# A fused attention, gated and token/channel mixer on one core: channel stage in blocks of 384 tokens, its operands made in the token stage

### What is the reference?

```python
# 1 attention with rotary positions
attn = softmax(scale * rot(q) @ rot(k).T) @ v          # (4, 8, 576, 64) -> x (4, 576, 512)
# 2 gated channel mix
x_prev = shift x by one token
xk = mu_k * x + (1 - mu_k) * x_prev ; xr = mu_r * x + (1 - mu_r) * x_prev
k = relu(xk @ w_k) ; v = k * k @ w_v ; x = sigmoid(xr @ w_r) * v
# 3 token and channel mixing: d_tok = 256, d_ch = 1536
xt = x.transpose(0, 2, 1)
h = np.maximum(xt @ w_tok1, 0.0) @ w_tok2
u = x + h.transpose(0, 2, 1)
h2 = np.maximum(u @ w_ch1, 0.0) @ w_ch2
return u + h2
```

### Which lines change?

The channel mix no longer goes by batch: the 2304 tokens are cut into six blocks of 384, two of which make a group (3 groups), and the hidden channels into three parts instead of two. That gives 9 steps, with 7 up and 7 down products each, of 384 columns and with two instead of three tiles of hidden channels. The layout of `xT` changes so that a block can cross a batch's end. GpSimd and ScalarE make all 21 operands in a ring of three buffers, beginning during the token stage; all are stored and each step, the first too, loads its operands into a ring of five. `up` has PSUM banks 0 to 3 and `down` 4 to 7, each with a copy buffer of its own. The token loops are written out, the first transposes of the token stage stand between the last gated products, `xs` (a copy of a batch) is gone, the 64-row matmul gets full rows with the lower half of the weight set to zero, and the first two channel products stand inside the last token batch. In the last part sums go to `y`, and output tiles have 128 rows. The core of the diff:

```diff
     PRODUCTS = 7
-    PARTS = 2
+    BLK = 384
+    SEG = BLK // 2
+    GROUPS = B * S // (2 * BLK)
+    PARTS = 3
     FP = CH // (PARTS * 2 * P)
     KP = KD // 2
     WIDE = FP * KP * P
-    STEPS = PARTS * B
+    STEPS = PARTS * GROUPS
+    KEEPS = GROUPS * PRODUCTS
+    TILES = B * S // P
+    PER = TILES // GROUPS
+    assert GROUPS * 2 * BLK == B * S and FP == 2 and PER == 6 and BLK % P == 0
     OPERAND = [0, 2, 4, 5, 1, 3, 6]
-    U_RING, H_RING = 4, 3
+    U_PREP, U_RING, H_RING = 3, 5, 3
...
-        u_t1, staged_0 = u_combined("u_t1")
+        u_prep = [r(f"u_prep{n}", [P, 2, KP, BLK], F32R) for n in range(U_PREP)]
+        u_t1, u_t2, u_t3 = (r(f"u_t{n}", [P, KP, BLK]) for n in (1, 2, 3))
+        u_op = [r(f"u_op{n}", [P, 2, KP, BLK], F32R) for n in range(2)]
+        r = Region(2 * FLOAT * PRODUCTS * 2 * WIDE, W_END)
+        y = [r(f"y{i}", [P, KD, 2 * BLK]) for i in range(2)]
...
+        def x_column(token):
+
+            return token + token // S + 1
+
+        def in_pairs(x):
+
+            return x.rearrange("p t (s c) -> p t s c", s=2)
+
+        def x_block(n, k):
+
+            at = x_column(n * BLK)
+            step = x_column(n * BLK + SEG) - at
+            return in_pairs(x_rows[:, KP * k:KP * (k + 1), at:at + 2 * step])[:, :, :, 0:SEG]
+
+        def y_block(j, half, k):
+
+            return in_pairs(y[j % 2][:, KP * k:KP * (k + 1), half * BLK:(half + 1) * BLK])
+
...
-        def up_bank(i, q):
-
-            return FP if (q in (2, 3, 4)) != (i == 0) else 0
-
-        def down_bank(j, q):
-            return FP if (q not in (2, 3, 4)) != (j == STEPS - 1) else 0
-
...
+        def up_bank(q):
+
+            return 2 if q in (2, 3, 4) else 0
+
+        def down_bank(q):
+            return 6 if q in (2, 3, 4) else 4
+
...
+        def x_bank(b, n):
+
+            return psum[:, n % (2 if b else FULL), :]
+
+        def ring(n, size):
+
+            return n % size, n // size
...
+        def batches_added(s):
+
+            return 4 + 2 * KD * (((s + 1) * 2 * BLK + S - 1) // S)
...
-            def load_u(i, q):
-                n, use = u_use(i, q)
-                up_used(sp, i, q)
-                sp.wait_ge(u_op_kept[n], PRODUCTS * B // U_RING * 16)
-                sp.dma_start(u_op[n][:, :, :, :].rearrange("p a t n -> p a (t n)").bitcast(F32), u_kept[i - B, q, :, :, :]).then_inc(u_op_in[n], 16)
+            def keep_u(n):
+                i, use = ring(n, U_PREP)
+                sp.wait_ge(u_lo_ready, n + 1)
+                sp.dma_start(u_kept[n // PRODUCTS, n % PRODUCTS, :, :, :], u_prep[i][:, :, :, :].rearrange("p a t n -> p a (t n)").bitcast(F32)).then_inc(u_op_kept[i], 16)
+
+            def load_u(n):
+                i, use = ring(n, U_RING)
+                kept, times = ring(n % KEEPS, U_PREP)
+                if n >= U_RING:
+                    sp.wait_ge(up_product, (n - U_RING + 1) * FP)
+                sp.wait_ge(u_op_kept[kept], 16 * (times + 1))
+                sp.dma_start(u_op[i][:, :, :, :].rearrange("p a t n -> p a (t n)").bitcast(F32), u_kept[n % KEEPS // PRODUCTS, n % PRODUCTS, :, :, :]).then_inc(u_op_in[i], 16)
...
-            for m in range(6 * (B - 2), 6 * B):
+            for n in range(PRODUCTS):
+                keep_u(n)
+                if 0 < n <= U_RING:
+                    load_u(n - 1)
+            for n in range(U_RING, STEPS * PRODUCTS):
+                if n + 2 < KEEPS:
+                    keep_u(n + 2)
+                q, i = ring(n - U_RING, PRODUCTS)
+                if q == 0 and i > GROUPS and i % GROUPS == 1:
+                    for x in range(PRODUCTS):
+                        sp.wait_ge(down_product, ((i - 2) * PRODUCTS + x + 1) * KP)
+                        load_down_w(i // GROUPS, x)
+                load_u(n)
+                if i % GROUPS == GROUPS - 1 and i + 1 < STEPS:
+                    load_up_w(i // GROUPS + 1, q)
+            for m in range(TILES):
                 store_out(m)
             for n in range(3):
-                sp.wait_ge(stored[n], 16 * 2 * B)
...
+            pool.wait_ge(w_lo, N_W)
+            g.memset(wt1_lo[0:TAIL, FULL, :].bitcast(F32), 0.0).then_inc(tail_zeroed, 1)
 
...
-                        pool.wait_ge(u_lo_ready, PRODUCTS * (b + 1))
+                    if j < GROUPS:
+                        pool.wait_ge(u_lo_ready, PRODUCTS * (s + 1))
                     else:
-                        pool.wait_ge(out12, j - B + 1)
-                x = x_part(b, *((0, 1), (1, 1), (1, 0))[n])
-                g.tensor_tensor(x, x, first[:, 0:KP, :], ALU.add).then_inc(first_added, 1)
...
+            for s in range(GROUPS):
+                rest_u(s, 0)
+                combine_u(s, 1)
+                rest_u(s, 1)
+                combine_u(s, 2)
+                rest_u(s, 2)
+                combine_u(s, 3)
+                rest_u(s, 3)
+                combine_u(s, 4)
+                for q in range(4, PRODUCTS):
+                    rest_u(s, q)
+            for j in range(STEPS):
+                for n in range(3):
...
                     ins.then_inc(v_ready, 1)
+                    if turning and d == 0:
+                        pe.wait_ge(r_exp, KD * (CHUNKS + 1))
+                        pe.wait_ge(x_gated, KD * 3)
+                        for n in range(FULL):
+                            turn_x(0, n)
+                if turning:
+                    turn_x(0, FULL)
...
+            def turn_x(b, n):
+
+                at = column(b, 0, 0) + 1 + min(n * P, S - P)
+                if b:
+                    pe.wait_ge(xn_lo_ready, b * NT + max(n - 1, 0))
+                elif n == FULL:
+                    pe.wait_ge(xn_lo_ready, 1)
+                for a in range(KD):
+                    ins = t.transpose(x_bank(b, n)[:, a * P:(a + 1) * P], xT[:, column(0, 0, a) + at:column(0, 0, a) + at + P], ident[:, :])
+                ins.then_inc(xn_turned, 1)
...
-                        pe.wait_ge(xs_ready, b)
-                    x = [xs[:, a, at:at + P] for a in range(KD)]
-                pe.wait_ge(xn_lo_ready, b * NT + (n + 1))
-                for a in range(KD):
-                    ins = t.transpose(psum[:, n % 2, a * P:(a + 1) * P], x[a], ident[:, :])
-                ins.then_inc(xn_turned, 1)
+            gated(CHUNKS - 1, turning=True)
+
...
                     for n in range(FULL):
                         if f == 0:
-                            pe.wait_ge(xn_lo_ready, b * NT + (n + 3))
+                            pe.wait_ge(xn_lo_ready, b * NT + (n + 1 if b else FULL))
                         three(dst, (wt1_hi[:, n, cols(f)], wt1_lo[:, n, cols(f)], xn_hi[:, n, :], xn_lo[:, n, :]), n == 0, False)
                     if f == 0:
-                        pe.wait_ge(xn_lo_ready, b * NT + (NT + 2))
+                        pe.wait_ge(xn_lo_ready, b * NT + NT)
                     t.matmul(dst, wt1_hi[:, FULL, cols(f)], xn_hi[:, FULL, :], start=False, stop=False)
-                    t.matmul(dst, wt1_lo[TAIL:P, FULL, cols(f)], xn_hi[TAIL:P, FULL, :], start=False, stop=True).then_inc(h1_ready, 1)
+                    t.matmul(dst, wt1_lo[:, FULL, cols(f)], xn_hi[:, FULL, :], start=False, stop=True).then_inc(h1_ready, 1)
 
...
-            pe.wait_ge(r_exp, KD * (CHUNKS + 1))
-            pe.wait_ge(x_gated, KD * 3)
-            for n in range(NT):
-                turn_x(0, n)
-            pe.wait_ge(w_lo, N_W)
-            with pe.Fori(0, B - 1) as b:
-                token(b, True)
-            token(B - 1, False)
...
+            def up(i, q, turning=False):
+                n, use = ring(i * PRODUCTS + q, U_RING)
+                bank = up_bank(q)
+                pe.wait_ge(up_w_in[q], 16 * (i // GROUPS + 1))
+                pe.wait_ge(u_op_in[n], 16 * (use + 1))
+                if q == 0:
+                    if i:
+                        pe.wait_ge(c12_ready, i)
                     else:
-                        pe.wait_ge(u_op_in[n], 16 * (use - PRODUCTS * B // U_RING + 1))
-                    if q == 0 and i == 1:
-                        pe.wait_ge(c21_ready, 1)
-                    if q == 0 and i > 1:
-                        pe.wait_ge(out21, i - 1)
-                    if q == 2 and i == 1:
-                        pe.wait_ge(c12_ready, 1)
-                    if q == 2 and i > 1:
-                        pe.wait_ge(out12, i - 1)
...
-            def down(j, turning=False):
-                part = j // B
...
+            def down(j, q, turning=False):
...
+                pe.wait_ge(down_w_in[q], 16 * (j // GROUPS + 1))
+                pe.wait_ge(h_lo_ready, j * PRODUCTS + q + 1)
+                if q == 0:
+                    if j:
+                        pe.wait_ge(out12, j)
+                    else:
+                        pe.wait_ge(u_added, 2 * KD * B + 4)
+                if q == 2:
+                    if j:
+                        pe.wait_ge(out21, j)
+                    if j == STEPS - 2:
+                        pe.wait_ge(out_staged, PER)
```

(113 more changed lines are left out.)

433 lines of the change are left out of this document (160 added, 273 removed).

### What did one profiled run look like?

The page is one execution under the profiler, slowest core; times in us unless marked ns, Lnnn a source line. Parts: engine busy times, 40 slices in busy tenths (PEclk is TensorE's granted clock), DMA queues, the critical chain, the costliest instruction groups (busy, mean ns, idle before and its releaser), DMA issues.

```text
span 978.0 us, 19070 instructions
## 1 busy us (share of the span) xinstructions
PE 940.7 (96%) x6720; PEld 888.2 (91%) x6720; DVE 758.2 (78%) x1260; ACT 557.8 (57%) x1276; POOL 529.6 (54%) x575
## 2 busy tenths in 40 slices
PE   4999999999999989999999999999989999999998
PEld 3888888888888879899999999787989999999998
DVE  5888888888888869999999986354486775675675
ACT  3999999999999963544444453333334332323334
POOL 6787787787787426777777730012585540221122
PEclk9999999999999989999999999999999999999999
DMA  4233323332222102554554430552342286937303
GB/s 109 61 84 80 84 73 80 106 85 58 63 52 61 36 13 74 146 149 142 161 147 146 143 106 0 230 221 97 136 179 98 98 330 219 308 105 218 99 24 97
DMA packets 140778, 115.36 MB, mean 118 GB/s; under 512 B 66944, under 2 KB 123296, under 8 KB 140704
## 3 DMA queue, kind: packets, MB, share of 16 engines
q1 hardware_dynamic: 140416, 114.09, 37.0%
q10 hardware_dynamic: 288, 0.33, 0.1%
HBM read 71.05 MB, written 43.34 MB: 117 GB/s over the span
## 4 chain that ended last, share of the span: by engine, by line
PE 73%; ACT 16%; issue 5%; DVE 5%; DMA 0%; SPq 0%; DVEq 0%; ACTq 0%
PE psum L920 18%; PE psum L921 18%; PE psum L922 18%; ACT probs L1194 5%; PE psum L908 5%; PE psum L888 4%; PE psum L870 4%; ACT pT_hi L1207 3%; ACT pT_whole L1207 3%; PE psum L902 3%; ACT qT L1177 2%; PE psum L859 2%; ACT o_lo L1214 2%; PE psum L1008 1%; PE psum L1155 1%
## 5 line engine op out<-in xcount | busy, mean ns | idle before, releaser
L888 PE MATMUL psum<-ident,probs 128*128 128x128 f32 x800 | 121.5, 277 | 5.3 <-ACT pT_whole L1207 5.3
L1464 DVE TENSOR_REDUCE neg_max<-psum 128x1 f32<-128x576 f32 (+1 forms) x160 | 119.8, 749 | 6.4 <-PE psum L870 4.9
L1194 ACT ACTIVATE probs<-psum,neg_max 128x576 f32<-128x576 f32 (+1 forms) x160 | 118.1, 738 | 6.3 <-DVE neg_max L1464 4.7
L813 POOL TENSOR_TENSOR xT<-xT,first 128x576 f32<-128x576 f32 x24 | 46.1, 1947 | 139.1 <-ACT first L1392 139.1
L888 PEld LDWEIGHTS psum<-ident,probs 128*128 128x128 f32 x800 | 96.1, 142 | 18.8 <-ACT pT_whole L1207 12.1
L870 PE MATMUL psum<-kT_hi,qT 128*128 128x288 f32 x320 | 102.2, 334 | 2.0 <-DVE kT_lo L1448 1.4
L920 PE MATMUL psum<-u_op,up_w 128*128 128x288 f32 x336 | 100.2, 298 | 3.9 <-DVE c L1656 1.8
L920 PE MATMUL psum<-h_op,down_w 128*128 128x288 f32 x336 | 99.6, 297 | 1.5 <-DVE xT L1704 1.5
L921 PE MATMUL psum<-h_op,down_w 128*128 128x288 f32 x336 | 99.6, 297 | 0.0
L921 PE MATMUL psum<-u_op,up_w 128*128 128x288 f32 x336 | 99.1, 295 | 0.0
L922 PE MATMUL psum<-u_op,up_w 128*128 128x288 f32 x336 | 98.9, 294 | 0.0
(11 more groups left out here) (165 smaller groups left out, 3019.4 us busy)
## 6 DMA issues: line engine op xcount, KB each, us to landing
u_kept<-u_op SPq DMA_DIRECT2D x28, 576.0 KB, 2.7
u_op<-u_kept SPq DMA_DIRECT2D x28, 576.0 KB, 4.7
up_w<-up_w_kept SPq DMA_DIRECT2D x14, 768.0 KB, 9.3
down_w<-down_w_kept SPq DMA_DIRECT2D x14, 768.0 KB, 9.8
raw_piece<-in_moe_w_ch_dram SPq DMA_DIRECT2D x96, 64.0 KB, 2.5
up_w_kept<-piece_hi SPq DMA_DIRECT2D x12, 448.0 KB, 2.8
up_w_kept<-piece_lo SPq DMA_DIRECT2D x12, 448.0 KB, 3.7
down_w_kept<-piece_hi SPq DMA_DIRECT2D x12, 448.0 KB, 2.8
```

Of the source, the lines that this page charges most:

```text
L813: g.tensor_tensor(x, x, first[:, 0:KP, :], ALU.add).then_inc(first_added, 1)
L888: ins = t.transpose(bank[:, at:at + P], probs[i][:, tile, at_key:at_key + P], ident[:, :])
L1194: a.activation(probs[i][0:m, tile, :].rearrange("p (x n) -> p x n", x=2), score_banks[(NT * kk + tile) % 2][0:m, :, 0:HALF], ACT.Exp, bias ...
L1464: d_.tensor_reduce(neg_max[0:m, at:at + 1], score_banks[at][0:m, :, 0:HALF], AX.XY, ALU.max, negate=True).then_inc(maxed, 1)
```

### How fast was the old version?

| | before |
|---|---|
| median of 3 runs | 979.78 us |
| the profiled execution's own time | 979.86 us |
| span of the profile | 978.0 us |
| PE busy, share of the span | 940.7 us, 96% |
| PEld busy | 888.2 us, 91% |
| DVE busy | 758.2 us, 78% |
| ACT busy | 557.8 us, 57% |
| POOL busy | 529.6 us, 54% |
| share of PE in the chain that ended last | 73% |

### What was expected?

From 620 us to the end TensorE was taken to set the time, so only gaps and columns per instruction could move the end. Terms of -16.5 + 5 = -11.5 us gave 968 us, 956 to 977 in 8 of 10 cases.

### Did it help?

The kernel now needs 1.8% more time.

| | before | after |
|---|---|---|
| median | 979.84 us (4 runs) | 996.58 us (4 runs, 995.57 to 998.55) |
| ratio, 95% interval | | 1.0176 (1.0159 to 1.0194) |
| span of the profile | 978.0 us | 996.8 us |
| PE busy, share of the span | 940.7 us, 96% | 940.1 us, 94% |
| PE in the chain that ended last | 73% | 59% |

The account below looks back on a forecast made before the run.

Parts of the forecast that it names:

- The token stage: Before the channel stage: transposes put between the last gated products, -3.5 us; full rows for the 64-row matmul, 8 times, -3 us.
- Columns per matmul: Channel stage on TensorE: 1512 matmuls of 384 columns take 263 us against 266 for 2016 of 288, -3 us.
- Fewer output turns: Output: six turns of 24 fewer, at some 0.4 us each, -2.5 us.
- shorter stalls: Last token products through first channel steps: separate banks and copies, channel started inside the last batch, -4.5 us.
- late sums: First down products: GpSimd makes all operands before its first accumulation, to 716 or 725 us; sums wanted from 713, +3 us.
- the DMA traffic: Operand loads: reading back 63 operands instead of 28 raises a DMA share that was 0.80 with no wait, 0 us.
- The later down steps: GpSimd's accumulations grow to 2.6 us and 27, products shrink to 2.1 us; a step's fifth product may wait, +2 us.
- The way to slower: Two banks cover a copy, VectorE and GpSimd delay each other, nine steps stall 2.5 us each: about 986 us; slower 0.07.

### Why was the prediction wrong?

The forecast was 968 us, 11.5 us faster; the kernel came out 16.7 us slower. The main cause is the start of the channel stage, the ramp: the stretch from the first channel product to the end of the first down step. Against matmuls one after the other at the full granted clock ("full speed") it lost 25.4 us, where before it lost 4.0. The forecast had this stretch 1.5 us shorter (4.5 us of stalls gone, 3 us added because GpSimd's sums come late, nothing for the added DMA traffic). With operands used where they were made and most of GpSimd's work on them left out, the loss was 5.2 us and the kernel took 976.41 us. The second cause is the later down steps, forecast to lose 2 us more; the steps behind the ramp lost 8.6 us more. The times of stretches here are from profiles, and the profiled execution was the slowest of four, 18.8 us longer than the one before.

**The token stage (forecast -6.5 us): right.** The channel stage could start 6.7 us earlier, counted without the two products placed inside the last batch. With this part alone put into the kernel before, it took 974.37 us instead of 980.19 (ratio 0.994, 0.992 to 0.996).

**Columns per matmul (forecast -3 us): right in kind.** 384 columns start every 0.173 us (forecast 0.174), 288 every 0.1326: 262.0 us instead of 267.4, -5.4.

**Fewer output turns (forecast -2.5 us): given back.** One block of turns of 2.7 us is gone, but the last two down steps, which run on for 36.4 us, lose 7.3 us in turns and stalls instead of 3.7: with the other block of turns +0.9 together.

**The first steps (forecast -4.5 for shorter stalls, +3 for late sums, 0 for the DMA traffic): wrong, and the main cause of the slowdown.** The step that failed is above all the zero. The added DMA traffic was set to nothing because the DMA share had been at 0.80 without a wait. But that share was of a stretch, 790 to 830 us, in which no operand was being made. Here each operand is stored and, in the first pass too, loaded again, and its buffer, one of three, is free only once the store has landed, 6.8 us (median) after its issue. ScalarE, which does its work in order, passed the stores' delay on: TensorE waited for it three times, 10.6 us in all, 6.9 us of it because ScalarE, waiting for a store, had not yet copied the first product out of PSUM. Another 4.1 us it waited for operands that had been made 18 us before and were still on their way back. The DMA engines moved 408 GB/s from 704 to 744 us, at which the 1.57 MB of an operand take 3.9 us. The Trainium skill ("DMA: Bandwidth & Descriptors", Specifications) gives a ceiling of 435 GB/s for a core's DMA engines; the trace agrees as far as it goes, with at most 430 GB/s in any 8 us of the ramp.

With the operands of the first pass used where they were made, in eight buffers, no wait for an operand and 1.9 us of waits for ScalarE were left, and the first two products and the token matmuls behind them lost 1.7 us instead of 10.0. But the kernel still took 990.11 us and the ramp still lost 17.8: a second cause came forward, for which the forecast's sum had no term either. It had counted GpSimd's own work for the operands rightly (65 us forecast, 61.2 us busy) and asked only when the first down step's sums come, +3. Waits for VectorE's sums were 2.7 us in the changed kernel, so that price was fair. What it left out is that this work slows VectorE: with operands in place, four of VectorE's operations took 2.1 to 2.6 us each instead of 0.95 from 699.4 to 708.8 us, and TensorE then waited 3.4 us for VectorE to take a product out of PSUM, and 4.5 us more for it in the first down step (where VectorE itself waited 0.8 us for GpSimd's sum).

So behind the first two products two chains ran side by side, the transfers, and VectorE with GpSimd beside it. With only GpSimd's work for the operands narrowed to a few columns the ramp lost 24.3 us; with only the loads narrowed, 22.2; with both chains lifted, 5.2. TensorE's clock adds to it: where it had stood still, the granted clock fell to the lower level, and matmuls of 384 columns started every 0.32 us instead of 0.173. That is 4.0 of the 25.4 us in the changed kernel and 4.7 of the 17.8 us with operands used in place; with both chains lifted the clock did not fall. The forecast had no term for it.

**The later down steps (forecast +2 us): right in place, wrong in size and cause.** These are the six between the first and the last two. They lose 9.7 us (15.74 to 16.49 us each for 14.56 us of matmuls), and the up steps between them another 1.6; before, the steps behind the ramp lost 2.7 together, 1.9 of it in the second down step. The prediction looked for the moment at which GpSimd's sums are ready. What delays the next product is VectorE, which must free its PSUM bank. With GpSimd's additions cut to a few columns the steps took 14.80 us and the kernel 985.47 us; with GpSimd then adding scratch buffers for which nobody waits, they took 17.20 to 17.26 us. So it is not the wait for GpSimd's sums; it is GpSimd's work beside VectorE. While it runs, a VectorE operation with two SBUF inputs took 2.41 us instead of 1.02, and ended 0.82 us after the GpSimd addition it had met; one that reads PSUM kept its 0.94. The Trainium skill ("GPSIMD Engine Reference", Specifications) says that the two engines share their SBUF interfaces, with contention for VectorE instructions that have two SBUF inputs; the trace agrees in which operations are hit, and adds the size.

But where the additions run is only half of it. With the three additions moved to VectorE, so that GpSimd was idle and nothing stretched, the steps still took 16.5 us and the kernel 998.99 us. The change left VectorE no slack: per product it is busy as long as before (26.4 us for 303 matmuls, 18 to a product, from 790 to 830 us before; 29.1 us for 219, 12 to a product, after: 1.6 us in both), while the product that covers it shrank from 18 x 0.1326 = 2.39 us to 12 x 0.1733 = 2.08 us. The additions into `xT` grew by half, with three parts instead of two. In the kernel before the same contention is visible (1.77 us instead of 1.05) and, from the third down step on, free: with the additions cut there, those steps stayed at 16.71 us.

**The way to slower (986 us) was named with the right engines,** VectorE and GpSimd delaying each other, with a stall of 2.5 us in each of nine steps. Measured were 1.2 to 1.9 us in six of them. It lacked the transfers and the clock, which made the larger part of the loss, and the forecast gave slower as a whole 7 chances in 100.

What stays open: single profiles differ by up to 3 us in what the two first up steps lose, so single runs do not order effects of that size. Whether a larger ring alone, with the operands still read back, would have lifted the stores' delay was not tried, nor how far the order of ScalarE's work alone could shorten the ramp. In the changed kernel, the two repairs that leave the computation whole (operands in place, another order on VectorE) brought 986.78 us; the kernel before with the token part alone, 974.37 us, beats both kernels.

### What carries over to other kernels?

Before making products shorter, add up what the other engines must do within one product, with the durations that they have while GpSimd works beside them, and ask which bank or buffer the next product waits for; slack that costs nothing before can be the whole margin. When a buffer is freed by a store, the store's latency under full DMA engines is part of the making, and reading back what was just stored doubles the bytes. When two chains run side by side, lifting one shows little: narrow each, then both, before saying which one matters. Look at the granted clock behind every standstill of TensorE: here it added 4 us to a loss of 21.

### What did the runs show of the hardware that was not expected?

- VectorE's operations on 128 x 768 float32 with both inputs in SBUF take 0.95 us alone and up to 2.62 us beside GpSimd; with one input in PSUM they take 0.94 to 0.96 us in either case. It is not a slowdown by a factor: in the changed kernel, from 688 us on, 32 of them began while a GpSimd operation ran, and every one ended 0.81 to 0.84 us after that operation, as if it had been held until then. They took 0.96 to 2.60 us, the short ones being those that began when GpSimd was nearly done.
- It goes both ways: GpSimd's operations on 128 x 32 elements took 0.25 us for the most part when its work for the operands was cut to a few columns. In the middle of a down step, with its additions cut and full-size ones to scratch buffers between them, they took 0.96 to 0.97 us; one of them, at 798.93 us, ended 0.12 us after VectorE's operation of 2.41 us.
- TensorE's granted clock fell when it stood still in the ramp. Windows of the changed kernel:

```profile
672.00:680.00 8.00, 6.03 (x30) 5.04 (x28) 1.39 (x2) 4.36 (x6) 5.42 (x5) 1.00 0.96 306
680.00:688.00 8.00, 3.04 (x10) 3.07 (x11) 0.00 (x0) 1.60 (x3) 6.35 (x4) 0.56 1.01 406
688.00:696.00 8.00, 8.00 (x50) 8.00 (x49) 3.04 (x7) 2.39 (x3) 4.18 (x3) 0.80 1.00 413
```

  The clock fell during the standstill of 6.9 us that ended at 684.97 us. The mean from 680 to 688 us was 0.56, near the lower of the two levels (1.2 of 2.4 GHz), and 0.80 from 688 to 696 us. The channel matmuls in it start 0.32 us apart instead of 0.173, and the 48 token matmuls behind them took 7.37 us instead of the 6.37 us they took where operands were used in place: together 2.6 us. A second, shorter fall around 744 us, at the end of the first down step, cost another 1.5 us.
